# Router logits of four token chunks move from TensorE to VectorE, and eight weight blocks are streamed

**Profiler page.** The page is one execution under the profiler, slowest core; times in us unless marked ns, Lnnn a source line. Parts: engine busy times, 40 slices in busy tenths (PEclk is TensorE's granted clock), DMA queues, the critical chain, the costliest instruction groups (busy, mean ns, idle before and its releaser), DMA issues.

```text
span 1002.4 us, 15402 instructions
## 1 busy us (share of the span) xinstructions
PE 980.8 (98%) x6140; PEld 906.0 (90%) x6140; DVE 389.6 (39%) x952; ACT 332.7 (33%) x572; POOL 180.0 (18%) x162
## 2 busy tenths in 40 slices
PE   6899999999999999999999999999999999999996
PEld 6899989989999998998998999889898989898994
DVE  4455331420411320320334566727272644536320
ACT  1332432411511511511423434424243433333320
POOL 3674340100010020020020311110202011111202
PEclk9999999999999999999999999999999999999998
DMA  9986489410020020020018178274635546351403
GB/s 323 363 265 236 162 232 314 140 64 0 1 94 0 0 95 0 0 95 0 1 65 283 66 138 240 57 209 98 187 81 129 144 116 157 106 136 23 115 11 41
DMA packets 74953, 119.89 MB, mean 120 GB/s; under 512 B 12112, under 2 KB 43088, under 8 KB 73744
## 3 DMA queue, kind: packets, MB, share of 16 engines
q1 hardware_dynamic: 58576, 78.62, 25.3%
q0 software_dynamic: 12432, 35.29, 14.7%
q10 hardware_dynamic: 3888, 5.19, 1.4%
HBM read 90.44 MB, written 41.33 MB: 131 GB/s over the span
## 4 chain that ended last, share of the span: by engine, by line
PE 96%; DMA 3%; issue 0%; SPq 0%; POOLq 0%; POOL 0%; ACT 0%
PE bank L519 29%; PE bank L521 29%; PE bank L520 29%; DMA kv_in<-vn 2%; PE bank L581 1%; PE bank L602 1%; PE bank L570 1%; PE bank L532 1%; PE bank L555 1%; DMA result<-y_out,idx 1%; PE bank L594 1%; PE bank L530 1%; PE bank L574 0%; POOLq L86 0%; PE bank L612 0%
## 5 line engine op out<-in xcount | busy, mean ns | idle before, releaser
L519 PE MATMUL bank<-x_hi,w_sb 128*128 128x384 f32 x576 | 194.8, 338 | 0.0
L521 PE MATMUL bank<-x_hi,w_sb 128*128 128x384 f32 x576 | 192.7, 334 | 0.0
L520 PE MATMUL bank<-x_lo,w_sb 128*128 128x384 f32 x576 | 192.6, 334 | 0.0
L1047 DVE TENSOR_TENSOR h_raw<-bank,sig 128x384 f32<-128x384 f32 x64 | 35.7, 558 | 239.6 <-PE bank L521 239.5
L1486 POOL DMA_INDIRECT result<-y_out,idx x40 | 63.6, 1590 | 358.1 <-ACT y_out L948 236.7
L1471 POOL DMA_INDIRECT rows_scratch<-yt,slot_i x36 | 38.6, 1072 | 396.1 <-DVE slot_i L1156 386.9
L520 PEld LDWEIGHTS bank<-x_lo,w_sb 128*128 128x128 f32 x576 | 108.2, 188 | 0.2
L519 PEld LDWEIGHTS bank<-x_hi,w_sb 128*128 128x128 f32 x576 | 108.2, 188 | 0.2
L521 PEld LDWEIGHTS bank<-x_hi,w_sb 128*128 128x128 f32 x576 | 108.1, 188 | 0.0
L519 PE MATMUL bank<-wo_hi,h_hi 128*128 128x512 f32 x216 | 86.5, 400 | 0.0
L519 PE MATMUL bank<-xa_hi,w_hi 128*128 128x384 f32 x256 | 85.8, 335 | 0.0
(11 more groups left out here) (157 smaller groups left out, 1803.4 us busy)
## 6 DMA issues: line engine op xcount, KB each, us to landing
w_in<-w SPq DMA_DIRECT2D x8, 2048.0 KB, 9.1
w_raw<-w SPq DMA_DIRECT2D x32, 512.0 KB, 6.9
rows_scratch<-pads POOLq DMA_DIRECT2D x8, 1290.0 KB, 24.8
xa_in<-rows_scratch SPq DMA_DIRECT2D x32, 192.0 KB, 7.3
result<-zeros POOLq DMA_DIRECT2D x1, 4864.0 KB, 49.8
qk_in<-qT SPq DMA_DIRECT2D x16, 288.0 KB, 5.1
qk_in<-kT SPq DMA_DIRECT2D x16, 288.0 KB, 6.0
kv_in<-kn SPq DMA_DIRECT2D x16, 256.0 KB, 5.8
```

The source lines that it names most:

```text
L519: pe.matmul(o, a_hi, b_hi, start=first, stop=False)
L520: pe.matmul(o, a_hi, b_lo, start=False, stop=False)
L521: return pe.matmul(o, a_lo, b_hi, start=False, stop=last)
L1047: return dve.tensor_tensor(o, a, b, op)
```

**Starting point.**

- time, median of 3: 1004.11 us
- profiled execution: 1004.29 us, span 1002.4 us
- TensorE busy: 980.8 us (98%)
- VectorE, ScalarE, GpSimd busy: 389.6 (39%), 332.7 (33%), 180.0 us (18%)
- chain that ended last: TensorE 96%, DMA 3%
- TensorE's waits, 0 to 250 us: 6.7 + 2.6 + 1.8 + 0.8 us
- chunk 2's output phase: 288.21 us to 315.25 us (the next chunk's first matmul)
- its first tile copied by ScalarE: 296.34 us, 0.59 us long
- its x rounded by ScalarE: 300.04 us, 1.48 us long
- pads, 8 DMAs of 1290 KB: 24.8 us from issue to landing
- zeros to the result, 4864 KB: 49.8 us from issue to landing

**Task.**

```python
x = attention(q, k, v)                  # 4 x 8 heads x 576 x 64 -> 2304 tokens x 512; decayed, no softmax
x = (sigmoid(x @ w_gate) * (x @ w_val)) @ w_out             # 512 -> 1536 -> 512
noisy = x @ r_gate + log1p(exp(x @ r_noise)) * noise        # the router: 8 experts
out = sum over each token's best 2 experts of weight * (relu(x @ w1[e]) @ w2[e])
```

**Change tried.** In chunks 1 to 4 the logits are sums of products on VectorE: one `tensor_tensor_reduce` of 512 elements for each tile and each of 16 router columns, with the router's weights turned to rows once, stored, and read back to all partitions. The room for them is that of weight blocks 4 to 7. So the split weights of blocks 4 to 11 are stored once, and from chunk 2 these eight blocks are read anew in each chunk, in a ring of four places. The weights of blocks 3 to 11 are loaded by blocks of 128 columns. The pads of the experts' lists are written in two parts: the first in the last eight attention units on ScalarE's queue, the rest, with the zeros of the result, behind the first chunk's scatter. The router's steps start one block later in chunks 2 to 5.

```diff
+        wr_all = Region(96 * KIB, RING_W * 8 * KIB).place("wr_all", [P, 2 * E, D])
...
+            def store_block(f):
+                sp.wait_ge(weight_lo_ready, 2 * f + 2)
+                sp.dma_start(w_split[f - HELD], wb_sb[:, f - 3, :, :, :].bitcast(F32).rearrange("p a k c -> p (a k c)"),
+                             ).then_inc(split_stored, 16)
...
+            def stream(f):
+                sp.dma_start(wb_sb[:, FB - RING_W - 3 + f % RING_W, :, :, :].bitcast(F32).rearrange("p a k c -> p (a k c)"),
+                             w_split[f - HELD]).then_inc(streamed[f % RING_W], 16)
...
-            with sp.Fori(1, NCH) as c:
-                sp.wait_ge(val_ready, FB * c)
-                load_x(c)
+            for f in range(HELD, FB - 3):
+                store_block(f)
+            sp.wait_ge(val_ready, FB)
+            load_x(1)
+            for f in range(FB - 3, FB):
+                store_block(f)
+            sp.wait_ge(split_stored, 16 * STREAMED)
+            sp.wait_ge(wr_rows_stored, 16)
+            sp.wait_ge(val_ready, FB + HELD + RING_W)
+            sp.dma_start(wr_all[:, :, :], r_rows.rearrange("(a e) d -> a e d", a=1).to_broadcast([P, 2 * E, D])
+                         ).then_inc(wr_all_in, 16)
+            with sp.Fori(0, NCH - 2) as i:
+                for f in range(HELD, HELD + RING_W):
+                    sp.wait_ge(val_ready, FB * i + FB + f + RING_W + 1)
+                    stream(f)
+                load_x(i + 2)
+                for f in range(HELD + RING_W, FB):
+                    sp.wait_ge(val_ready, FB * i + 2 * FB + f - RING_W + 1)
+                    stream(f)
...
+            def turn_wr():
+                for k in range(KB):
+                    mm = pe.matmul(YT[0:2 * E, P * k:P * k + P], wr[:, k, :], ident, start=True, stop=True)
+                mm.then_inc(wr_rows_ready, 1)
...
-                        if j and f == 3:
+                        if on_pe and j and f == 3:
                             turn_y(c, j - 1)
-                        if j and f == 9:
+                        if on_pe and j and f == 9:
                             logits(c, j - 1)
...
+            def prefill(e):
+                act.dma_start(rows[e * REGION:e * REGION + CH, :].rearrange("(n p) c -> p n c", p=P),
+                              pads.rearrange("p (a c) -> p a c", a=1).to_broadcast([P, TJ, ROW])
+                              ).then_inc(prefilled[e], 16)
...
+            def logits(c, turn, j, columns, first=False):
+                if 0 in columns:
+                    dve.wait_ge(y_copied, TJ * c + j + 1)
+                for e in columns:
+                    n = 2 * E * j + e
+                    if not first or n >= 2:
+                        dve.wait_ge(logit_step, 2 * E * TJ * turn + n - 1)
+                    spent = (yT[:, :, :].rearrange("p k t -> p (k t)"), bank[6][:, :])[n % 2]
+                    dve.tensor_tensor_reduce(spent, yt[:, j, 0:D], wr_all[:, e, :], 1.0, 0.0, ALU.mult, ALU.add,
+                                             lg[:, j, e:e + 1]).then_inc(logit_step, 1)
...
+            COLUMNS = (range(0, 5), range(5, 9), range(9, 13))
+            LAST_COLUMNS = range(13, 2 * E)
+
+            def mlp(c, prev, turn=None, last=False):
                 at = [0]
+                later = 2 if turn is None else 3
                 for f in range(FB):
+                    if turn is not None and f < 3:
+                        logits(prev, turn, TJ - 1, COLUMNS[f])
                     dve.wait_ge(sig_ready, FB * c + f + 1)
                     dve.wait_ge(val_ready, FB * c + f + 1)
                     tt(h_raw[:, f, :], bank[2 + f % 2][:, 0:CH], sig[f % 2][:, :], ALU.mult).then_inc(h_ready, 1)
...
                 if not last:
                     x_rest(c + 1)
+                    following = 0 if turn is None else turn + 1
+                    if turn is None:
+                        dve.wait_ge(wr_all_in, 16)
+                    logits(c, following, 0, range(2 * E), first=turn is None)
+                    logits(c, following, 1, range(2 * E))
...
+            for e in range(E):
+                pool.dma_start(rows[e * REGION + CH:e * REGION + FULL, :].rearrange("(n p) c -> p n c", p=P),
+                               pads.rearrange("p (a c) -> p a c", a=1).to_broadcast([P, TE - TJ, ROW])
+                               ).then_inc(rest_filled, 16)
+            pool.dma_start(out.rearrange("(p n) (c d) -> p (n c) d", p=P, d=P),
+                           zeros[:, :].rearrange("p (a d) -> p a d", a=1).to_broadcast([P, OUT_ROWS // P * KB, P])
+                           ).then_inc(zeroed, 16)
```

More of the change, by code:

```diff
@@ L43 @@
 OUT_ROWS = N + P
+HELD = 4
+RING_W = 4
+STREAMED = FB - HELD
 C_ID, C_TRI, C_ONE = 0, P, 2 * P
@@ L88, in program @@
         rows = nc.dram_tensor("rows_scratch", (E * REGION, ROW), F32, kind="Internal").ap()
+        r_rows = nc.dram_tensor("r_rows", (2 * E, D), F32, kind="Internal").ap()
+        w_split = nc.dram_tensor("w_split", (STREAMED, P, 4 * KB * P), F32, kind="Internal").ap()
         def sem(name):
@@ L145, in program @@
         x_hi, x_lo, x_raw = Region(52 * KIB, 12 * KIB).split("x", [P, KB, CH])
-        w_sb = Region(64 * KIB, 96 * KIB).place("w_sb", [P, 4, 4, KB, CH], F32R)
-        w_raw = nc.alloc_sbuf_tensor_at("w_raw", [P, 4, 4, KB, CH], F32, offset=base + 64 * KIB)
+        wa_sb = Region(64 * KIB, 24 * KIB).place("wa_sb", [P, 4, KB, CH], F32R)
+        wa_raw = nc.alloc_sbuf_tensor_at("wa_raw", [P, 4, KB, CH], F32, offset=base + 64 * KIB)
+        wb_sb = Region(88 * KIB, 72 * KIB).place("wb_sb", [P, FB - 3, 4, KB, P], F32R)
+        wb_raw = nc.alloc_sbuf_tensor_at("wb_raw", [P, FB - 3, 4, KB, P], F32, offset=base + 88 * KIB)
+        wr_all = Region(96 * KIB, RING_W * 8 * KIB).place("wr_all", [P, 2 * E, D])
         h_hi, h_lo, h_raw = Region(160 * KIB, 36 * KIB).split("h", [P, FB, CH])
@@ L222, in program @@
         weight_in = [sem(f"weight_in{g}") for g in range(4)]
+        split_stored = sem("split_stored")
+        streamed = [sem(f"streamed{i}") for i in range(RING_W)]
+        wr_rows_ready = sem("wr_rows_ready")
+        wr_rows_copied = sem("wr_rows_copied")
+        wr_rows_stored = sem("wr_rows_stored")
+        wr_all_in = sem("wr_all_in")
+        logit_step = sem("logit_step")
+        rest_filled = sem("rest_filled")
         wo_in = [sem(f"wo_in{i}") for i in range(4)]
@@ L331, in program, with weight @@
         HALF_DMAS = P // Q + 1
+        def weight(t, t_b, f, i):
+            return t[:, i, :, P * f:P * f + P] if f < 3 else t_b[:, f - 3, i, :, :]
         def rows_of(t):
@@ L391, in load_unit, with load_weight, load_block @@
                 sp.dma_start(kv_in[r][P - TAIL:P, 2 * NBLK, :], vt[b, hp]).then_inc(vt_dma[r], 16)
-            def load_weight(g, i):
-                if g == 3:
-                    sp.wait_ge(attn_ready, 12)
-                w = (w_gate, w_val)[i][:, CH * g:CH * g + CH]
-                sp.dma_start(w_raw[:, g, 2 + i, :, :], w.rearrange("(k p) f -> p k f", p=P)).then_inc(weight_in[g], 16)
+            def load_weight(i):
+                w = (w_gate, w_val)[i][:, 0:CH]
+                sp.dma_start(wa_raw[:, 2 + i, :, :], w.rearrange("(k p) f -> p k f", p=P)).then_inc(weight_in[0], 16)
+            def load_block(f):
+                if f == 9:
+                    sp.wait_ge(attn_ready, 12)
+                for i in range(2):
+                    w = (w_gate, w_val)[i][:, P * f:P * f + P]
+                    sp.dma_start(wb_raw[:, f - 3, 2 + i, :, :], w.rearrange("(k p) f -> p k f", p=P)
+                                 ).then_inc(weight_in[f // 3], 16)
+            def store_block(f):
+                sp.wait_ge(weight_lo_ready, 2 * f + 2)
+                sp.dma_start(w_split[f - HELD], wb_sb[:, f - 3, :, :, :].bitcast(F32).rearrange("p a k c -> p (a k c)")
+                             ).then_inc(split_stored, 16)
+            def stream(f):
+                sp.dma_start(wb_sb[:, FB - RING_W - 3 + f % RING_W, :, :, :].bitcast(F32).rearrange("p a k c -> p (a k c)"),
+                             w_split[f - HELD]).then_inc(streamed[f % RING_W], 16)
             load_unit(0)
@@ L401, in _ @@
             load_unit(2)
-            load_weight(0, 0)
+            load_weight(0)
             load_unit(3)
-            load_weight(0, 1)
+            load_weight(1)
             load_unit(4)
             load_unit(5)
-            load_weight(1, 0)
+            load_block(3)
             load_unit(6)
-            load_weight(1, 1)
+            load_block(4)
+            load_block(5)
             load_unit(7)
@@ L414, in _ @@
             load_unit(8)
-            load_weight(2, 0)
+            load_block(6)
             load_unit(9)
-            load_weight(2, 1)
+            load_block(7)
+            load_block(8)
             for u in range(10, 15):
                 load_unit(u)
-            load_weight(3, 0)
-            load_weight(3, 1)
+            load_block(9)
```

(126 more changed lines are left out.)

**Effect.** The kernel needs nearly the same time, 0.33% more.

The changed kernel takes 1007.25 us (median of 9 runs, 1006.19 to 1009.59) against 1004.11 us before (9 runs), a ratio of 1.0033 with a 95% interval of 1.0024 to 1.0042: 3.1 us slower. The profiled execution took 1008.25 us, with a span of 1006.3 us.

What follows compares the result with a forecast made beforehand. TensorE was taken to bound the kernel in the chunks, busy 98% of the span. From 1004.1 us: 13.4 saved, plus 8 for waits, 10 for late x and 2 for attention, about 1010 us; range 994 to 1023 us.

Steps and rivals of the forecast that it cites:

- x of chunk 2: At the first passage between chunks, x queues behind router rows and streamed blocks, beside pads and zeros: 10 us late, costing 10 us.
- TensorE's saving: Router logits and turning leave TensorE's output matmuls: 1.17 us a tile, 14.0 us for twelve tiles.
- the step at the logits: Each tile's router logits stretch the step between output matmuls to 1.04 us, where other steps average 0.23 us.
- the step at the turning: Each tile's turning of the logits stretches the step between output matmuls to 0.59 us, where others average 0.23 us.
- A product's cost: On VectorE, 48 products of 512 elements a chunk, estimated at 0.61 us each.
- No slack in VectorE's order: Before the next chunk's first gated product, 37 products take 22.6 us, ending near 35.2 us; TensorE's value matmuls are due at 35.1.
- the allowance: Waiting for VectorE's reduction at passages between chunks: 2 us in each of four chunks, 8 us.
- Attention and the weights' turn: Smaller weight packets and pads in attention cost 2 us; turning the router weights once gives back about 0.6 us of the saving.
- forecast of slower: Whole kernel: slower at chance 0.56, against faster 0.34 and within 0.2% 0.10.

**Why the prediction was right, and which terms were mis-sized.**

The kernel went from 1004.11 to 1007.25 us. The main cause: moving the router's logits off TensorE does save about 16.7 us, and one late transfer takes most of it back. The input x of chunk 2 (768 KB) took 20.2 us to land, VectorE's program order put 37 products behind it that need no x, and TensorE stood 12.25 us for the gated product behind those. With only the order on VectorE changed, so that the first tile's 16 products come before the subtraction for x, the kernel took 993.1 us in place of 1007.25, with x as late as ever.

Step by step:

- **TensorE's saving** was forecast at 1.17 us a tile, 14.0 us for twelve. It is 1.39 us a tile: measured over eleven tiles in the kernel with x ahead of the streamed blocks and the first tile's products ahead of the subtraction, where TensorE never waited for VectorE in these chunks. That makes an estimated 16.7 us for twelve. The forecast counted only the step at the logits and the step at the turning; the step behind each is 0.31 us in place of 0.23, which adds 0.16 us a tile. The last 0.06 us was not traced.
- **A product's cost** was forecast at 0.61 us from start to start, from operations of other sizes. It is 0.612 us: the accumulator's read of 0.08 to 0.14 us starts together with the next product and adds nothing that shows. The Trainium skill, in "Vector Engine (DVE) Microarchitecture Reference", section 5.2 on measured stream behaviour, gives 1.0417 ns a column and about 75 ns an instruction, by which 512 columns would take an estimated 608 ns; this trace agrees with 612 ns.
- **No slack in VectorE's order**: the forecast had the gated product of block 0 ready at 35.2 us after the output phase's start and TensorE needing it at 35.1 us, and allowed 2 us of waiting at each of four passages from one chunk to the next. With x of chunk 2 on time (x ahead of the streamed blocks, the pads and zeros held back, VectorE's order as in the change) the product ended 35.1 us after that start and TensorE waited 0.31 us, so the reckoning held and the allowance was too large. The three later passages of the changed kernel waited 3.1, 0.6 and 0.2 us, 3.9 us for the forecast 6. With x ahead of the streamed blocks they waited 0.7 us in all: most of what is over the edge came from x, not from the products.
- **x of chunk 2** was forecast to be 10 us late behind 8 MB in its queue and beside 9 MB of pads and zeros. VectorE's subtraction started 22.2 us after the output phase did, and 10.2 us after it where x had a free road, so it was 12 us late. The mechanism held, with two flaws. Of the 8 MB, the 4 MB of router rows had landed before x was issued. And the size was near partly by luck: the forecast took 10.0 us as the time of x beside such writes, but that is the median of 15.7 us beside them and 4.4 us without. x took 20.2 us with the blocks ahead and the writes beside it, 15.5 us with the blocks out of its way, 12.0 us with the pads and zeros held back, and 5.0 us with neither. The Trainium skill, in "DMA: Bandwidth & Descriptors", section "Issuing engines are not separate DMA queues", states that transfers started by ScalarE, SyncE or GpSimd run on the same 16 DMA engines and interleave. These runs agree: holding back the writes on GpSimd's queue shortened a read on SyncE's queue by 8.2 us.
- **Attention and the weights' turn** were forecast at 2 + 0.6 us. The last sigmoid of chunk 0 is 0.24 us later (128.26 for 128.02 us), the start of chunk 1 1.52 us; TensorE's eight extra matmuls lie between (130.17 to 131.15 us, about 1.0 us). So smaller weight packets and pads during attention cost next to nothing.
- **The clock** was in no term. After the wait of 12.25 us TensorE was granted the lower level, 1.2 GHz (0.50 of full speed in the row from 258.00 to 260.70 us), and the next ten matmuls took 3.30 us from start to start (257.70 to 261.00 us) where the usual 0.173 us each makes 1.73: 1.6 us.

The forecast's terms add up to 1010.7 us, 6.6 us more than before, which it rounded to about 1010. The sum with the measured sizes: -16.7 for the tiles, +16.2 for the waits, +1.6 for the clock, +1.5 until chunk 1, is +2.6 us; the two spans differ by 3.9 us and the medians by 3.1 us, and the rest was not traced. The forecast of slower was right for the right reason, with 2.7 us too little saved, 1.8 us too much waiting and 1.1 us too much until chunk 1, against which the clock's 1.6 us stood in no term. It hung on one estimate: without the lateness of x the sum falls below the time before. The forecast said so itself, with about 993 us if x overtook the pads and products started 0.61 us apart; with x ahead of the blocks and the pads and zeros held back, the kernel took 991.11 us.

That the loss was no price of the new method is shown by the same method with two orders changed, x ahead of the streamed blocks and the first tile's products ahead of the subtraction: 989.23 us, 1.5% faster than before the change.

**What to carry to other kernels.**

When work moves to an idle engine, do not ask only whether it has time for it; write down the order of its queue, and see which transfer each instruction waits for. Work that is ready must not stand behind a wait that it does not need: one instruction moved here was worth 14 us. And a transfer that an engine will soon wait for is issued ahead of bulk that nothing waits for yet, on its own queue and on the others: held up by either one alone, x still took 12.0 or 15.5 us in place of 5.0 us. When a row of the profile gives a median of few transfers, look at each of them: here 10.0 us stood for 4.4 and 15.7.

**What was not expected of the hardware.**

A product with a sum, `tensor_tensor_reduce`, shows as two instructions, yet costs no more from start to start than the estimate for a plain operation of its size (0.612 us for 512 elements, estimated at 0.61), whether its discarded output goes to on-chip memory or to TensorE's result bank.

TensorE came back at the lower clock after waits of 12.25, 7.21 and 4.13 us (its first matmul 0.69 us long each time), and not after those of 3.10 and 2.56 us (0.45 us). The granted clock around two of them, from 240 to 262 us, first for the kernel with the pads and zeros held back until x of chunk 2 was subtracted (a wait of 4.13 us), then for the one with the first tile's products ahead of the subtraction (2.56 us): span of the row, busy time of TensorE's matmuls, its weight loads, VectorE, ScalarE and GpSimd, clock, DMA share, GB/s.

```profile
240.00:262.00 22.00, 17.87 (x89) 17.55 (x88) 19.62 (x60) 3.56 (x8) 0.00 (x0) 0.84 0.85 280
```

```profile
240.00:262.00 22.00, 19.44 (x113) 19.12 (x112) 19.85 (x62) 7.46 (x13) 0.00 (x0) 1.00 0.50 148
```
